# Attention and moment products in four column groups of 32 in place of two of 64

### Which function is being tuned?

```python
a, b = einsum('rd,bhsd->bhsr', S1, x), einsum('rd,bhsd->bhsr', S2, x)     # r = 8
phi(x) = einsum('bhsi,bhsj->bhsij', a, b).reshape(..., 64)
kv = einsum('bhsf,bhsd->bhfd', phi(k), v)          # the moments, 64 x 32 per head
z = sum(phi(k), axis=2)                            # 64 per head
attn = einsum('bhsf,bhfd->bhsd', phi(q), kv) / (einsum('bhsf,bhf->bhs', phi(q), z) + 1e-6)
x = attn as (4352, 128); xn = x / rms(x) * rms_g
y = (silu(xn @ w_gate) * (xn @ w_val)) @ w_out
logits = y @ phi2; d = softmax over the tokens; c = softmax over the slots
slots = d.T @ y; per expert relu(slots @ w1) @ w2; out = c @ slots_out
```

### What was edited?

Both kinds of product are cut in two by their stationary columns. `attention` takes 32 tokens per product instead of 64 and goes through the four quarters of a tile; `moments` takes 32 of a head's 64 features and thus also writes four groups of 32 partitions in turn. The moving operand keeps its 66 columns, so it is sent twice as often: 272 products instead of 136 in attention, and 288 instead of 144 in the moments. Waits and signals stay where they were, and so do all the other engines' instructions.

```diff
--- before.py
+++ after.py
@@ -1046,6 +1046,10 @@
 
                 return [(slice(x * SR, (x + 1) * SR), slice(t * P + x * SR, t * P + (x + 1) * SR)) for x in range(2)]
 
+            def quarters(t):
+
+                return [(slice(x * NS, (x + 1) * NS), slice(t * P + x * NS, t * P + (x + 1) * NS)) for x in range(P // NS)]
+
             def keep_clock(n, bk):
 
                 for _ in range(n):
@@ -1104,9 +1108,9 @@
                         whole = not (jn == NB)
                         bk = (bank_a, bank_b)[t // 2] if whole else bank_a
                         col = slice(((t % 2) * HP + hp) * 2 * DA, ((t % 2) * HP + hp + 1) * 2 * DA)
-                        for x, (rows, tok) in enumerate(halves(t)):
-
-                            moments_of = kv[:, b if whole else 2 * t + x, hp, :]
+                        for x, (rows, tok) in enumerate(quarters(t)):
+
+                            moments_of = kv[:, b if whole else 2 * t + x // 2, hp, :]
                             ins = mm(bk[rows, col], qpT[jn % 2][:, hp, tok], moments_of)
                 ins.then_inc(s_nd_ps, 1)
 
@@ -1205,9 +1209,11 @@
                             for hp in pairs:
                                 for x in range(2):
                                     h = 2 * hp + x
-                                    ins = mm(mom_b(b)[x * FT:(x + 1) * FT, hp, :], kp[g][:, t, h * FT:(h + 1) * FT],
-                                             v_aug[:, G3 * g + t, 2 * hp:2 * hp + 2, :],
-                                             start=(g == 0 and t == 0), stop=(g == NG - 1 and t == G3 - 1))
+                                    for f in range(0, FT, NS):
+                                        ins = mm(mom_b(b)[x * FT + f:x * FT + f + NS, hp, :],
+                                                 kp[g][:, t, h * FT + f:h * FT + f + NS],
+                                                 v_aug[:, G3 * g + t, 2 * hp:2 * hp + 2, :],
+                                                 start=(g == 0 and t == 0), stop=(g == NG - 1 and t == G3 - 1))
                 if NG - 1 in groups:
                     ins.then_inc(s_kmom_done, 1)
 
```

### Where does the old version spend its time?

How to read it: one execution, slowest core, us unless ns; L and a number is a source line. 1 busy time by engine, 2 the same in 40 slices (tenths; PEclk the granted TensorE clock), 3 DMA queues, 4 the chain that set the end, 5 groups by cost and what they waited for, 6 DMA issues and landing times.

```text
span 293.8 us, 6615 instructions
## 1 busy us (share of the span) xinstructions
PE 282.3 (96%) x2553; PEld 231.8 (79%) x2553; DVE 230.0 (78%) x444; ACT 157.0 (53%) x299; POOL 30.9 (11%) x50
## 2 busy tenths in 40 slices
PE   7789999999999999999999999999999999999992
PEld 6677887888888888888888888888788878798581
DVE  4758799957999789679998896798689667976524
ACT  2466654635566556345664553466546646556522
POOL 2089010000100100003101000110010003000000
PEclk9999999999999999999999999999999999999996
DMA  7999990222023102212221022169310321510008
GB/s 177 350 239 228 246 283 6 34 40 74 0 34 47 24 9 39 39 28 78 33 44 24 11 40 39 25 226 379 54 28 11 50 37 26 144 24 8 0 4 303
DMA packets 65392, 25.61 MB, mean 87 GB/s; under 512 B 50001, under 2 KB 62034, under 8 KB 65362
## 3 DMA queue, kind: packets, MB, share of 16 engines
q1 hardware_dynamic: 64786, 24.78, 35.2%
q10 hardware_dynamic: 576, 0.43, 0.6%
HBM read 17.45 MB, written 2.23 MB: 67 GB/s over the span
## 4 chain that ended last, share of the span: by engine, by line
PE 79%; SPq 8%; DVE 5%; DMA 3%; issue 2%; ACT 0%; DVEq 0%; ACTq 0%
PE bank L1043 76%; SPq L367 4%; DMA q_in<-in_q 3%; PE bank L1123 1%; DVE area L1035 1%; DVE hid L879 1%; SPq L391 1%; SPq L373 1%; DVE hl L890 1%; SPq L395 1%; SPq L371 1%; DVE area L772 0%; PE bank L1339 0%; PE bank L1216 0%; DVE cmax_a L946 0%
## 5 line engine op out<-in xcount | busy, mean ns | idle before, releaser
L601 ACT ACTIVATE silu<-bank 128x512 f32<-128x512 f32 (+1 forms) x108 | 62.0, 574 | 80.5 <-PE bank L1043 79.6
L879 DVE TENSOR_TENSOR hid<-bank,silu 128x512 f32<-128x512 f32 (+1 forms) x108 | 70.8, 656 | 28.2 <-PE bank L1043 24.7
L890 DVE TENSOR_TENSOR hl<-hid,hh 128x512 fp32r<-128x512 f32 (+1 forms) x108 | 70.9, 657 | 0.1
L609 ACT ACTIVATE hh<-hid 128x512 fp32r<-128x512 f32 (+1 forms) x107 | 64.4, 602 | 3.1 <-DVE hid L879 2.6
L1043 PE MATMUL bank<-xh,wgh 128*128 128x512 f32 (+1 forms) x108 | 42.5, 393 | 0.8 <-DVE hid L879 0.5
L1043 PE MATMUL bank<-hh,woh 128*128 128x512 f32 (+1 forms) x108 | 42.7, 395 | 0.0
L1043 PE MATMUL bank<-xh,wvh 128*128 128x512 f32 (+1 forms) x108 | 41.0, 380 | 0.0
L1043 PE MATMUL bank<-hh,wol 128*128 128x512 f32 (+1 forms) x108 | 41.0, 379 | 0.0
L1043 PE MATMUL bank<-xl,wgh 128*128 128x512 f32 (+1 forms) x108 | 40.9, 379 | 0.0
L1043 PE MATMUL bank<-xh,wgl 128*128 128x512 f32 (+1 forms) x108 | 40.9, 379 | 0.0
L1043 PE MATMUL bank<-xh,wvl 128*128 128x512 f32 (+1 forms) x108 | 40.9, 379 | 0.0
(11 more groups left out here) (148 smaller groups left out, 331.5 us busy)
## 6 DMA issues: line engine op xcount, KB each, us to landing
area<-in_moe_w SPq DMA_DIRECT2D x8, 512.0 KB, 6.8
area<-in_moe_w SPq DMA_DIRECT2D x1, 4096.0 KB, 13.1
area<-area SPq DMA_DIRECT2D x112, 32.0 KB, 2.0
q_in<-in_q SPq DMA_DIRECT2D x16, 128.0 KB, 3.4
y_nat<-in_v SPq DMA_DIRECT2D x4, 512.0 KB, 7.2
out<-area SPq DMA_DIRECT2D x8, 256.0 KB, 2.6
area<-in_k SPq DMA_DIRECT2D x14, 128.0 KB, 6.3
y_nat<-area SPq DMA_DIRECT2D x112, 16.0 KB, 1.8
```

The lines of the kernel that those rows point to most:

```text
L601: act.activation(silu[n][:, 0:w], gate_b[n][:, 0:w], ACT.Silu).then_inc(s_silu_ready, 1)
L609: act.activation(hh[m % NH][:, 0:w], hid[m % 2][:, 0:w], ACT.Copy).then_inc(s_hh_ready, 1)
L879: dve.tensor_tensor(hid[n][:, 0:w], val_b[n][:, 0:w], silu[n][:, 0:w], ALU.mult).then_inc(s_hid_ready, 1)
L890: dve.tensor_tensor(hl[m % NH][:, 0:w], hid[m % 2][:, 0:w], hh[m % NH][:, 0:w].bitcast(F32), ALU.subtract).then_inc(s_hl_ready, 1)
```

### How long did it take before?

| what | value |
|---|---|
| time, median of 2 runs | 299.26 us (296.66 to 301.86) |
| the profiled execution, its own time | 296.44 us |
| its span in the trace | 293.8 us |
| TensorE (PE) busy | 282.3 us, 96% of the span |
| its weight loads (PEld) | 231.8 us, 79% |
| VectorE (DVE) busy | 230.0 us, 78% |
| ScalarE (ACT) busy | 157.0 us, 53% |
| share of TensorE in the chain that ended last | 79% |
| instructions of TensorE | 2,553 products and 2,553 weight loads |
| mean granted clock | 0.992 |

### What was expected?

TensorE, busy for 96% of the span, was taken to bound the kernel; savings of 0.2 us in attention and 0.03 us in the moments summed to 0.2 us less, likeliest time 297.3 us, range 295.2 to 301.5 us.

### Did it help?

The edit cost 1.4% of the run time.

The changed kernel is slower: 301.32 us in the median of 11 runs (300.19 to 303.56), against 298.1 us (295.83 to 302.21, 10 runs) for the kernel before. The ratio is 1.0136, with a 95% interval of 1.0101 to 1.0171. It leaves out two slow executions of the kernel before, at 301.86 and 302.21 us. The profiled execution took 302.53 us, with a span of 299.9 us against 293.8 us.

A forecast was written before the change was run, and what follows sets the result against it.

The forecast's parts named there:

- The size of the products' cost: TensorE's attention and moments products: attention saves 0.2 us, the moments 0.03 us, summing to 0.2 us less, under 0.1%.
- a line between the rows for 32 and for 129 columns: TensorE in four groups: a straight line between 8.4 ns and 26.2 ns gives 14.7 ns per record of 66 columns.
- The rival named in the prediction: TensorE's doubled records keep about 30 ns each: 560 more cost 16.8 us, about 314 us; slower by over 2%, chance 0.04.
- the sentence that no wait would move by more than a fraction of a microsecond: Whole kernel: no other engine's work changes, and no wait moves by more than a fraction like the 0.2 us sum.
- no difference that can be measured: Whole kernel time: no measurable difference expected, likeliest 297.3 us; the two runs of before differ by 5 us.
- Within 2%: Whole kernel time: chance 0.93 for within 2%, against 0.03 for faster and 0.04 for slower by over 2%.

### Why was the prediction wrong: the products cost nothing, the instructions ahead of them do?

**The size of the products' cost was right.** The prediction summed the change to 0.2 us less. It took 14.7 ns between two records of 66 columns in four column groups, by a line between the rows for 32 and for 129 columns. Measured with the change, a record of the moments starts every (2280 - 223) / 143 = 14.4 ns (a product in f32 leaves two records in the trace). So twice the records in four groups took 2.28 us where half as many in two took 2.32 us. Attention went from 1.16 to 1.14 us a block. From the first wide product (512 columns, the first of the feed-forward layer) to the end the profiled executions took 272.5 us after and 272.0 us before. The rival named in the prediction, that the doubled records keep a pitch of 30 ns and cost 16.8 us, did not happen. The Trainium skill, "TensorEngine Tiling (Array Packing)", section "Instruction Overhead", gives each product an overhead of about 60 cycles; taken one after the other that would be 25 ns at 2.4 GHz, an estimate from that page. The 14.4 ns measured here show that it is at least not paid in turn by products of different column groups.

**The step that failed was the sentence that no wait would move by more than a fraction of a microsecond.** The prediction looked at time per product and at waits for other engines, and did not count instructions. The main cause of the slowdown is that TensorE runs out of instructions in the head of the kernel, its first 20 us or so, and stands still for 3.61 us. The change puts 68 more product records and as many weight loads ahead of the last four products of the first batch's moments. There, after 449 instructions, TensorE stands still from 14.05 to 17.66 us: the next 16 KB of instructions begin to arrive only at 15.03 us and have landed at 16.19 us. The kernel before comes to the same instruction count at about 20 us, 4 us after they have landed. The stall stood behind exactly 449 recorded instructions in each of the six traces that showed one, whatever the instructions were.

**It is the head alone.** With the first moments and the first attention whole and every later product still split, 456 of 560 extra records, there was no stall and the kernel took 297.44 us, ratio 0.9974 (0.9935 to 1.0013) to the one before. With the moments alone split it took 301.17 us, 1.0104 times the kernel before, with a stall of 3.85 us. With attention alone split, the same count falls at the end of the first attention; the stall was 1.37 us and the time 298.67 us, no measurable difference. And with nothing split, but 64 products of 32 x 32 columns ahead of the first moments, there was a stall of 4.21 us and a ratio of 1.0143 (1.011 to 1.0176).

**The fetch is late because the DMA engines are full.** With the same stream of TensorE, but the loads of the feed-forward weights and all behind them held back to about 13 us, the DMA share from 9 to 12 us fell from 0.93 to 0.03, the fetch began at 11.45 instead of 15.03 us, and the stall shrank from 3.61 to 0.22 us. This was one execution; in the seven other kernels the fetch began at 13.56 to 15.31 us. That kernel as a whole was not faster (303.7 us), since its weights came late. The Trainium skill, "Runtime: NRT & Kernel Launch", section "Instruction fetch mechanics", says that an engine's instructions are refilled in blocks of 16 KiB, which are 256 instructions, over a DMA queue of its own while the present block is being executed, and that this is mostly hidden. The trace agrees on the block of 16 KB; that it is hidden holds here for the middle of the run, where no such stall appears, and not for the head, where 3.6 us stood open.

**Why a stall in the head costs its full length, and more.** In the head TensorE feeds a chain: moments, their copy by VectorE, attention, normalisation, first wide product. VectorE had no work either during the 3.61 us. Behind the stall the granted clock was half from 17.10 to 23.93 us, and the work from the stall's position to the first wide product took 9.74 us where it takes 7.75 us in the kernel before: attention took 1.99 us instead of 1.16, and the 32 records behind it that only keep TensorE busy 5.33 instead of 3.84. Together that is 5.6 us in the profiled executions. With attention alone split, where the clock stayed whole, the first wide product came 1.5 us late behind a stall of 1.37 us, so little more than the stall itself. The ratio over all runs, 1.0136 of 298 us, is some 4 us. The kernel before happened to be profiled at 296.44 us, under its median, and the changed kernel's mean clock was 0.977 to 0.990 from execution to execution, so the part of the clock may vary; no trace shows the stall and the clock in the unprofiled executions.

**The range and the verdict.** The measured 301.32 us lies at the very top of 295.2 to 301.5 us, but "no difference that can be measured" is false: the interval of the ratio begins at 1.0101. Within 2% was right. That the time lies inside the range is luck: the range came from the 5 us between two runs of the kernel before and held no term for a stall.

**What stays open.** With 34 small products in the place of the 64, nothing split, the kernel took 297.25 to 302.22 us, with a stall of 3.18 us in the one execution that was traced. Why four of its ten executions were as short as the kernel before was not shown, so in that run the stall is shown and its cost is not. Nor was it shown why TensorE goes on only 1.4 to 1.9 us after the packet has landed, or why the fetch starts anywhere between 14.06 and 15.03 us in kernels whose streams are alike up to the first moments. In the changed kernel's profile, a further 0.91 us is a wait for a transfer of the queries' features near 219 us; whether it has to do with the change was not tried.

### What carries over to other kernels?

Count the instructions on the engine, not only the time of its products, wherever a change multiplies them in the first microseconds, while the DMA engines are full of input loads. More instructions that take no more time still move the point at which the engine needs its next 16 KB of them; idle time put down to "issue" ahead of an ordinary product, with an instruction packet landing just before it ends, is the sign. Splitting products over more column groups, with as many columns moved by twice the products, bought nothing here: each group got a record every 2 x 29.5 = 59 ns with two groups and every 4 x 14.4 = 58 ns with four.

### What did the runs show of the hardware that was not expected?

- TensorE stopped behind the 449th recorded instruction in six kernels with different streams, by 0.22 to 4.21 us, and went on 1.4 to 1.9 us after an instruction packet of 16 KB had landed (landed at 16.19 us and on at 17.66 us in the changed kernel).
- Products of four column groups, 66 columns each in f32, started every 14.4 ns per record, and those of two groups every 29.5 ns. The time for the same work is the same within 2%.
- Idle times of TensorE of 3.18, 3.61, 3.85 and 4.21 us, in four kernels, were each followed by half the granted clock for 6.83 us; after one of 1.37 us, in the kernel with attention alone split, the clock stayed whole.
